# Attention folded into two MLPs: one more weight cast in the fold, q_diag on another engine, the Exp table and the v load moved forward

## The edit

Four edits. The load of the first block of `v` is issued before the loads of `mid` on the same queue. ScalarE loads the Exp table directly behind its two square roots. The two `q_diag` products move from ScalarE to VectorE, between the inverse of the q norms and that of the k norms. A fifth piece of `mid` is cast in the fold (step 6), so the list of casts in the opening has one piece less in front. The four slots of the raw q and k buffers stay as they were.

```diff
+            load_v(v_b[0])
             mid_v = w_mid.rearrange("(t p) c -> p t c", p=P)
             for t in range(0, FT1, 4):
                 sp.dma_start(mid_raw[:, t:t + 4, :], mid_v[:, t:t + 4, :])\
                     .then_inc(mid_loaded[t // 4], 16)
-            load_v(v_b[0])
             sp.wait_ge(chunk_cut, CHUNKS)
...
             nc.scalar.activation(k_norms[:, :], k_sq[:, :], ACT.Sqrt).then_inc(k_norms_ready, 1)
-            act.wait_ge(tau_ident_ready, 1)
-            act.wait_ge(inv_q_ready, 1)
-            for m in range(CT):
-                nc.scalar.activation(q_diag[:, m, :], tau_ident[:, :], ACT.Copy,
-                                     scale=inv_q[:, m:m + 1]).then_inc(q_diag_ready, 1)
+            load_table(ACT.Exp, 1)
             nc.scalar.activation(score[:, 1, :], S_HIGH[1], ACT.Copy).then_inc(high_copied, 1)
-            load_table(ACT.Exp, 1)
             act.wait_ge(inv_k_ready, 1)
...
+            MID_EARLY = 5
...
                 if w < CT:
                     opening_vt(w)
-                elif w < 4 + CT:
+                elif w < CT + MID_EARLY:
                     mid_rows(w - CT)
...
-            opening_casts = iter([(mid_rows, n) for n in range(4, F1 * CT // PIECE)] +
+            opening_casts = iter([(mid_rows, n) for n in range(MID_EARLY, F1 * CT // PIECE)] +
                                  [(gate_val_piece, n) for n in range(2 * F2 * CT // PIECE)] +
                                  [(wout_rows, n) for n in range(F2 * CT // PIECE)])
...
             inverse(q_norms, q_norms_ready, inv_q, inv_q_ready)
+            dve.wait_ge(tau_ident_ready, 1)
+            dve.wait_ge(inv_q_ready, 1)
+            for m in range(CT):
+                nc.vector.tensor_scalar(q_diag[:, m, :], tau_ident[:, :], inv_q[:, m:m + 1], None,
+                                        ALU.mult).then_inc(q_diag_ready, 1)
             inverse(k_norms, k_norms_ready, inv_k, inv_k_ready)
```

## The program it belongs to

```python
qn = q / (norm(q, axis=tokens) + 1e-06)
kn = k / (norm(k, axis=tokens) + 1e-06)
s = kn.T @ qn / tau                      # 256 x 256
a = exp(s - s.max(-1)); a /= a.sum(-1) + 1e-09
x = v @ a                                # 6016 x 256
h = x @ w_in                             # 256 -> 2048
x = (h * clip(h + 3, 0, 6) / 6) @ w_out  # 2048 -> 256
g = x @ w_gate                           # 256 -> 1536
out = (silu(g) * (x @ w_val)) @ w_out2   # 1536 -> 256
```

## Where the time went without the edit

| | |
|---|---|
| median of 3 runs | 1166.18 us (1166.11 to 1166.35) |
| profiled execution: its time | 1166.78 us |
| profiled execution: its span | 1165.0 us |
| mean granted TensorE clock | 0.998 |
| PE busy | 1154.6 us (99%), 5262 matmuls |
| DVE busy | 572.4 us (49%) |
| ACT busy | 499.4 us (43%) |
| POOL busy | 43.6 us (4%) |
| the chain that ended last | PE 94%, DMA 2%, DVE 1%, ACT 1% |

### Profiler output for the unedited kernel

The page is one execution under the profiler, slowest core; times in us unless marked ns, Lnnn a source line. Parts: engine busy times, 40 slices in busy tenths (PEclk is TensorE's granted clock), DMA queues, the critical chain, the costliest instruction groups (busy, mean ns, idle before and its releaser), DMA issues.

```text
span 1165.0 us, 14417 instructions
## 1 busy us (share of the span) xinstructions
PE 1154.6 (99%) x5262; PEld 968.8 (83%) x5262; DVE 572.4 (49%) x848; ACT 499.4 (43%) x829; POOL 43.6 (4%) x42
## 2 busy tenths in 40 slices
PE   9999999999999999999999999999999999999998
PEld 8877888888888888888888888888888888888998
DVE  8876345435535535535534544543553553553443
ACT  8876434424424424433433433442443442442342
POOL 0253200000000000000000000000000000000000
PEclk9999999999999999999999999999999999999999
DMA  9930000001001001000000000000100100000000
GB/s 341 324 105 16 1 19 19 1 0 36 0 0 36 0 0 36 0 0 18 18 0 18 18 0 16 20 0 0 36 0 0 32 0 0 19 1 1 19 1 14
DMA packets 59545, 33.90 MB, mean 29 GB/s; under 512 B 50560, under 2 KB 54400, under 8 KB 59520
## 3 DMA queue, kind: packets, MB, share of 16 engines
q1 hardware_dynamic: 58432, 32.97, 10.1%
q10 hardware_dynamic: 1088, 0.59, 0.2%
HBM read 27.39 MB, written 6.16 MB: 29 GB/s over the span
## 4 chain that ended last, share of the span: by engine, by line
PE 94%; DMA 2%; DVE 1%; SPq 1%; ACT 1%; issue 0%; POOL 0%; DVEq 0%
PE ps L956 55%; PE pair L990 22%; PE y L990 16%; DMA q_raw<-in_q 1%; DMA v_nat<-in_v 1%; SPq L329 1%; SPq L318 0%; DVE parts L632 0%; DMA k_raw<-in_k 0%; DVE parts L639 0%; PE pair L934 0%; PE y L934 0%; DVE pair L651 0%; PE y L1012 0%; PE ps L1045 0%
## 5 line engine op out<-in xcount | busy, mean ns | idle before, releaser
L565 ACT ACTIVATE act_hi<-act_full 128x512 fp32r<-128x512 f32 (+1 forms) x336 | 209.4, 623 | 350.4 <-DVE act_full L777 205.2
L757 DVE TENSOR_TENSOR act_lo<-act_full,act_hi 128x512 fp32r<-128x512 f32 (+1 forms) x336 | 232.4, 692 | 233.2 <-ACT act_hi L565 233.2
L777 DVE TENSOR_TENSOR act_full<-factor,ps 128x512 f32<-128x512 f32 (+1 forms) x144 | 97.4, 676 | 231.7 <-PE ps L956 230.4
L768 DVE SCALAR_TENSOR_TENSOR act_full<-factor,ps 128x512 f32<-128x512 f32 (+1 forms) x192 | 129.3, 674 | 103.6 <-ACT factor L549 102.5
L549 ACT ACTIVATE factor<-ps 128x512 f32<-128x512 f32 (+1 forms) x192 | 113.1, 589 | 141.1 <-PE ps L956 141.1
L956 PE MATMUL ps<-vt_hi,eff_lo 128*128 128x512 f32 (+1 forms) x384 | 147.7, 385 | 0.0
L956 PE MATMUL ps<-vt_hi,eff_hi 128*128 128x512 f32 (+1 forms) x384 | 147.6, 384 | 0.0
L556 ACT ACTIVATE factor<-ps 128x512 f32<-128x512 f32 (+1 forms) x144 | 84.7, 588 | 145.3 <-PE ps L956 144.0
L990 PE MATMUL pair<-act_hi,mid_hi 128*128 128x512 f32 (+1 forms) x380 | 146.4, 385 | 0.2 <-DVE act_lo L757 0.2
L990 PE MATMUL pair<-act_hi,mid_lo 128*128 128x512 f32 (+1 forms) x380 | 146.3, 385 | 0.0
L956 PE MATMUL ps<-vt_lo,eff_hi 128*128 128x512 f32 (+1 forms) x384 | 145.7, 384 | 0.0
(11 more groups left out here) (139 smaller groups left out, 1308.1 us busy)
## 6 DMA issues: line engine op xcount, KB each, us to landing
v_nat<-in_v SPq DMA_DIRECT2D x44, 128.0 KB, 3.0
out<-y_nat SPq DMA_DIRECT2D x44, 128.0 KB, 2.7
k_raw<-in_k SPq DMA_DIRECT2D x9, 512.0 KB, 9.3
q_raw<-in_q SPq DMA_DIRECT2D x9, 512.0 KB, 10.3
win_raw<-in_moe_w_in SPq DMA_DIRECT2D x8, 256.0 KB, 10.9
mid_raw<-in_moe_w_out SPq DMA_DIRECT2D x4, 512.0 KB, 11.1
gate_raw<-in_moe_w_gate SPq DMA_DIRECT2D x2, 768.0 KB, 6.3
val_raw<-in_moe_w_val SPq DMA_DIRECT2D x2, 768.0 KB, 6.5
```

The lines of the kernel that those rows point to most:

```text
L565: nc.scalar.activation(act_hi[:, slot, 0:w], act_full[t % 2][:, 0:w], ACT.Copy)\
L757: nc.vector.tensor_tensor(act_lo[:, slot, 0:w], act_full[t % 2][:, 0:w], act_hi[:, slot, 0:w].bitcast(F32), ALU.subtract)\
L768: nc.vector.scalar_tensor_tensor(act_full[t % 2][:, 0:w], factor[:, 0:w], 1.0, H[bank_of(b)][:, 0:w], ALU.min, ALU.mult)\
L777: nc.vector.tensor_tensor(act_full[t % 2][:, 0:w], factor[:, 0:w], H[bank_of(b + 1)][:, 0:w], ALU.mult)\
```

## Timing with the edit

The edit hardly moved the run time (-0.37%).

| | before | after |
|---|---|---|
| median, 6 runs each | 1166.14 us (1164.76 to 1166.55) | 1161.39 us (1160.82 to 1162.25) |
| ratio after / before | | 0.9963, 95% interval 0.9951 to 0.9976 |
| span of the profiled execution | 1165.0 us | 1160.4 us |
| PE busy | 1154.6 us | 1152.9 us |

The busy time of TensorE fell by 1.7 us although it executes the same 5262 matmuls, so some of them ran faster. That is the first hint.

What follows compares the result with a forecast made beforehand. The prediction took TensorE to bound the kernel, so only its idle time could be regained: 1166.18 us less 2.5 us for the stall and 0.3 us for softmax and fold gives 1163.4 us, range 1162.6 to 1164.3 us.

Steps and rivals of the forecast that it cites:

- the removal of the stall: End of the opening's first MLP: TensorE's whole wait for the last val remainder goes, giving back about 2.5 us.
- each later cast: Opening's casts: a fifth mid piece in the fold moves these forward by one tile at least, 2.72 us per tile.
- The last remainder of `val`: On GpSimd, first MLP: it should end at 111.85 instead of 114.57 us, before TensorE asks for it.
- the other three edits: Softmax and fold: 0.3 us in all, 0.2 us at the first exponential and 0.1 us at the fold's second half.
- The row maximum: Softmax, on VectorE: delayed by the two products moved there from ScalarE; no separate size given.
- the exponential: Softmax: TensorE waits 0.5 us for the first one; a shorter chain should give back some 0.2 us.
- the second half of the fold: Its start: VectorE's 1.56 us wait for v should vanish, but TensorE gains only 0.1 us.
- the small packets of v: Strongest way to the other side: they delay the last q and k chunks some 3 us; time near 1166.4 us.
- the copies of x2: Called more likely than the full v delay: a wait for x2, hidden by the stall, eats 0.5 us or more.

## Review

### Why the prediction was right in its direction and too small

**The main cause.** The change removes one stall of TensorE in the first block, and the stall cost not only the 2.55 us in which the engine stood still but also 1.9 us behind it, because the granted clock of TensorE then fell from 1.00 (2.4 GHz) to 0.50 (1.2 GHz) and came back only between 118 and 119 us. With the fifth piece of `mid` cast in the fold and nothing else changed, the kernel took 1162.15 us against 1166.29 us, and the stretch from the end of the fold to the first product with `wout` shrank from 57.93 to 53.50 us, 4.43 us. With the whole change it is 53.48 us.

The second part of that price does not seem to be paid in every execution. Of 21 executions of the kernel before, 12 have a mean granted clock of 0.998 or less and a median of 1166.57 us, and 9 one of 0.999 or more and a median of 1164.76 us. The difference of 1.8 us is close to the 1.71 us of the lowered clock in the profiled execution. Against the 1161.39 us of the kernel after, the change is by these medians worth some 5.2 us in the first group and some 3.4 us in the second. Only one execution of the kernel before was traced, so that the stall is what sets the two groups apart is likely and not shown.

**The step that failed.** The forecast gave the removal of the stall "about 2.5 us", read straight from the list of waits, and had no term for what comes behind the stall. The mechanism and the place were right; the term was mis-sized, 2.5 us where 4.43 us came back, since the list of waits counts idle time and not the slow products behind it. Those were visible before the change: 36 products took 10.04 us behind the stall, where the same products in an unbroken run take 8.16 us. The overview on the page of the profile could not show it, as its slices are 29 us long and read 9 for 90% or more; in the window from 80 to 120 us of the kernel before the mean granted clock is 0.96, and in windows of 1 us it is 0.50.

**That it is the clock.** When ten spare products were put into the stall, the wait ended as late as before (2.55 us behind the last useful product), but the granted clock stayed at 1.00 and the products behind it took 8.50 us instead of 10.04 us. So 1.54 of the 1.9 us are given back by keeping the engine at work alone. The remaining 0.34 us were not taken apart. The times fit: with the spare products the median is 1164.80 us, and all 11 executions have a mean granted clock of 0.999 or more.

The Trainium skill, "TensorE: Matmul & The Clock Gate", section "What's actually happening", says that the array's clock is gated between 1.2 and 2.4 GHz by how busy the engine has been recently. The rows agree: 0.50 behind the idle stretch, 1.00 behind the filled one.

**The casts.** The forecast moved each later cast forward by one tile at least, and that was right. The last remainder of `val` was forecast to end at 111.85 us instead of 114.57 us and ended at 108.93 us, since its cast now also lies ahead of the 18 matmuls that close the first MLP. TensorE needs it at 111.7 us, so 2.8 us are to spare and the whole wait is gone, as forecast; had it ended when forecast, there would have been nothing to spare.

**The softmax and the fold.** The forecast gave the other three edits 0.3 us. With the v load, the Exp table and `q_diag` changed but the cast left as it was, the kernel took 1165.43 us against 1166.29 us, and the stretch from the first squared k norms to the fold's end was 17.65 us instead of 18.27 us, 0.6 us less. The row maximum is later by 0.06 us, as the forecast feared (3.59 instead of 3.53 us from the first squared norms), but the exponential starts 0.34 us earlier, because before it was held by ScalarE's own table load and now waits for the row maximum. The other quarter of a microsecond is a gap of 0.24 us of TensorE before the second half of the fold, which is closed because v no longer holds up VectorE. How the 0.6 us divide among the three edits was not run, but one trace bears on it: in the kernel that only adds the spare products, the softmax began 1.4 us later, v held up VectorE for 0.72 instead of 1.56 us, the gap was some 0.03 us, and the stretch took 18.03 us, 0.24 us less than before without any of the three edits.

This term is less firm than the first: in the kernel with the cast alone, where the softmax also began later, the stretch took 18.11 us. Measured against 18.03 to 18.27 us, the three edits are worth 0.4 to 0.6 us.

**What was feared and did not come.** The forecast feared that the small packets of v, now directly behind the last chunks of q and k, would hold those up by some 3 us. They did not: the profiled execution of the kernel after runs 0.39 us late at 25 us, before that load is issued, and 0.41 us late at the end of the chunks. And no wait for the copies of x2 appeared in the place of the stall: TensorE runs from 106 to 120 us without a wait.

**The sum.** 4.45 us for the stall and the clock, 0.60 us for the fold, less 0.41 us by which the chunks of the profiled execution ended later (it was behind already at 25 us, ahead of all edits), make 4.64 us, and the spans differ by 4.6 us.

### What to carry to other kernels

Where TensorE is busy without a break, price a stall of some microseconds by the first windows behind it as well as by the wait itself: look at the granted clock in windows of 1 us, and compare the pace of the products there with the pace elsewhere. Then compare the mean granted clock of several executions, since the clock's share need not be paid in each. Where such a stall cannot be removed, spare products into a free bank give back the clock's share of it, here 1.5 of 4.4 us. In an opening in which one piece is cast per tile, count the casts against the tiles ahead of the first reader; one too many cost 2.55 us of waiting here, nearly the 2.72 us of a tile.

### What the runs showed that had not been expected

The clock does not fall at a fixed distance behind an idle stretch. Behind the same 2.55 us, which ended at 114.6 us in both, it was low from about 115.0 us in the kernel before and only from about 116.1 us with the cast undone, and cost 1.71 us in both. With the cast undone the executions also fall into two groups: 7 of 11 with a mean granted clock of 0.998 or less (median 1165.87 us) and 4 with 0.999 (median 1163.88 us). In the kernel after, with the fifth piece alone and with the spare products, all 22 executions read 0.999 or more. (A reading near that border does not settle a single execution: the traced one with the fifth piece alone reads 0.999 with one fall in it.) What decides whether the clock falls behind such a stall was not run.

The same happened elsewhere by chance. In the profiled execution with the fifth piece alone, a chunk came late; TensorE waited 2.79 us up to 17.41 us, and its clock fell behind that:

```profile
core 0: us, PE busy (x), PEclk, DMA share, GB/s
...
16.00:18.00 2.00, 0.59 (x4) 1.00 1.00 355
18.00:19.00 1.00, 1.00 (x9) 0.99 1.00 330
19.00:20.00 1.00, 1.00 (x5) 0.50 1.04 385
...
22.00:23.00 1.00, 1.00 (x7) 0.80 1.00 393
```

The chunks of q and k are thus a second place where executions differ: their end lay between 48.45 and 50.11 us in the five profiled executions, one of each kernel, a spread nearly three times the fold's whole gain of 0.6 us.
